# The 64 tail tokens first, rounded part and remainder side by side in one stationary

### What is the reference?

```python
# attention, 4 batches, 8 heads, 576 tokens, 64 channels a head -> x[4, 576, 512]
theta = x @ w_theta
zr, zi = x * np.cos(theta), x * np.sin(theta)
y = np.einsum('ts,bsd->btd', w_tok_r, zr) + np.einsum('ts,bsd->btd', w_tok_i, zi)
u = x + y
x = u + np.maximum(u @ w_ch, 0.0)
# then a gated block: w_in, normalise, w_spatial over tokens, gate, w_out
```

### What does the change do?

In batches 1 to 3 the tail is the first of the five tiles. Its stationary `tail_parts` has the rounded part of x in columns 0 to 63 and the remainder in 64 to 127. Each of four such stationaries meets w_theta's two parts, 8 products in all. The upper half of the bank then holds hi*w, the lower half lo*w; ScalarE copies the lower half to SBUF, VectorE adds it to the upper half, and the angle is made for 64 rows. The sine reads the same rows as the cosine. Batch 0 stays as it was. The product lo*lo, left out before, is in the tail's sum now.

```diff
--- before.py
+++ after.py
@@ -133,7 +133,7 @@
              ("rowmax", [P, 2, NJ], f32), ("den", [P, 2, NJ], f32), ("rden", [P, 2, NJ], f32)],
             pair("w_ch", KD, DM) + pair("u", KD, S) + [("vtail_hi", [P, 2, FF], f32r)])
         m |= region(
-            pair("xs", XS, KD, P) + [("xtail", [P, KD, P], f32)]
+            pair("xs", XS, KD, P) + [("xtail", [P, KD, P], f32), ("tail_parts", [P, KD, P], f32r)]
             + [("turns", [P, XS, DM], f32),
                ("trig", [P, NZ, DM], f32)],
             [("hT", [P, KD, S], f32)] + pair("o", KD, S) + [("v", [P, VS, FF], f32), ("result", [P, 2, DM], f32)]
@@ -150,7 +150,7 @@
         stage, bias = m["stage"], m["bias"]
         qk, vv, near, mask, probs, probsT = (m[n] for n in ("qk", "vv", "near", "mask", "probs", "probsT"))
         rowmax, den, rden = (m[n] for n in ("rowmax", "den", "rden"))
-        xtail, turns, trig = (m[n] for n in ("xtail", "turns", "trig"))
+        xtail, tail_parts, turns, trig = (m[n] for n in ("xtail", "tail_parts", "turns", "trig"))
         hT, v, result = m["hT"], m["v"], m["result"]
 
         def parts(name):
@@ -186,6 +186,7 @@
             sem(n) for n in ("scored", "max_ready", "centered_ready", "exp_ready", "sum_ready", "den_ready", "rden_ready",
                              "probs_ready", "probs_turned", "probsT_ready"))
         values_mixed, xT_ready = sem("values_mixed"), sem("xT_ready")
+        lower_ready, summed = sem("lower_ready"), sem("summed")
         xtail_ready, xs_hi_ready, xs_lo_ready, theta_done, x_turned = (
             sem(n) for n in ("xtail_ready", "xs_hi_ready", "xs_lo_ready", "theta_done", "x_turned"))
         whole_ready, turns_ready, abs_ready, trig_ready, z_ready, z_hi_ready, z_lo_ready = (
@@ -348,8 +349,13 @@
         def bank(key):
             return psum[:, bank_of[key][0], :]
 
-        def rows(s):
-            return P if s < FULL else TAIL
+        def place(b, nth):
+
+            return (nth + FULL) % NS if b else nth
+
+        def halved(b, nth):
+
+            return b > 0 and place(b, nth) == FULL
 
         def tokens(n):
             return slice(n * HALF, (n + 1) * HALF)
@@ -503,9 +509,14 @@
                 nc.scalar.copy(xtail[:, :, :].rearrange("p c (a t) -> p c a t", a=2),
                                       xT[:, :, b, FULL * P:S][:, :, None, :].to_broadcast([P, KD, 2, TAIL])).then_inc(xtail_ready, 1)
 
-            def x_hi(b, s):
-                n = b * NS + s
+            def x_hi(b, nth):
+                n, s = b * NS + nth, place(b, nth)
                 act.wait_ge(xT_ready, x_here(b, s))
+                if halved(b, nth):
+                    if b > 1:
+                        act.wait_ge(theta_done, n - NS + 1)
+                    nc.scalar.copy(tail_parts[:, :, 0:TAIL], xT[:, :, b, FULL * P:S]).then_inc(xs_hi_ready, 1)
+                    return
                 if n >= XS:
                     act.wait_ge(theta_done, n - XS + 1)
                 if s == FULL:
@@ -515,16 +526,23 @@
                     src = xT[:, :, b, s * P:(s + 1) * P]
                 nc.scalar.copy(xs[0][:, n % XS], src).then_inc(xs_hi_ready, 1)
 
+            def lower_half(n):
+
+                act.wait_ge(theta_done, n + 1)
+                nc.scalar.copy(turns[0:TAIL, n % XS, :], bank(("theta", n))[TAIL:P, :]).then_inc(lower_ready, 1)
+
             def sines(n):
-                b, s = divmod(n, NS)
+                b, nth = divmod(n, NS)
+                s = place(b, nth)
                 act.wait_ge(turns_ready, n + 1)
                 if b:
                     act.wait_ge(z_lo_ready, splits(b - 1, KD - 1))
 
                 cos_rows, sin_rows = (slice(0, P), slice(0, P)) if s < FULL else (slice(0, TAIL), slice(TAIL, P))
+                angle_rows = cos_rows if halved(b, nth) else sin_rows
                 cos_at, sin_at = (s, FULL + s) if s < FULL else (2 * FULL, 2 * FULL)
                 nc.scalar.activation(trig[cos_rows, cos_at, :], turns[cos_rows, n % XS, :], ACT.Abs).then_inc(abs_ready, 1)
-                nc.scalar.activation(trig[sin_rows, sin_at, :], turns[sin_rows, n % XS, :], ACT.Sin, scale=TWO_PI)
+                nc.scalar.activation(trig[sin_rows, sin_at, :], turns[angle_rows, n % XS, :], ACT.Sin, scale=TWO_PI)
                 act.wait_ge(abs_ready, n + 1)
                 nc.scalar.activation(trig[cos_rows, cos_at, :], trig[cos_rows, cos_at, :], ACT.Sin, scale=-TWO_PI,
                                      bias=half_pi[cos_rows, :]).then_inc(trig_ready, 1)
@@ -648,6 +666,8 @@
                         x_tail(b)
                     if s + XS < NS:
                         x_hi(b, s + XS)
+                    if halved(b, s):
+                        lower_half(b * NS + s)
                     sines(b * NS + s)
                 if what == "table":
                     nc.scalar.activation(warm[:, :], half_pi[:, :], ACT.Sin)
@@ -710,28 +730,37 @@
 
             def angle(n):
 
-                theta = bank(("theta", n))[:, :]
+                b, nth = divmod(n, NS)
+                upto = TAIL if halved(b, nth) else P
+                theta, here = bank(("theta", n))[0:upto, :], turns[0:upto, n % XS, :]
                 dve.wait_ge(theta_done, n + 1)
                 if n >= XS:
                     dve.wait_ge(trig_ready, n - XS + 1)
-                whole = turns[:, n % XS, :].bitcast(i32)
+                if halved(b, nth):
+                    dve.wait_ge(lower_ready, b)
+                    nc.vector.tensor_tensor(theta, theta, here, ALU.add).then_inc(summed, 1)
+                    dve.wait_ge(summed, b)
+                whole = here.bitcast(i32)
                 nc.vector.tensor_scalar(whole, theta, TURN, None, ALU.mult).then_inc(whole_ready, 1)
                 dve.wait_ge(whole_ready, n + 1)
-                nc.vector.scalar_tensor_tensor(out=turns[:, n % XS, :], in0=theta, scalar=TURN, in1=whole,
+                nc.vector.scalar_tensor_tensor(out=here, in0=theta, scalar=TURN, in1=whole,
                                                op0=ALU.mult, op1=ALU.subtract).then_inc(turns_ready, 1)
 
             def rotate(n):
 
-                zs = z_planes(trig, n % NS)
+                zs = z_planes(trig, place(*divmod(n, NS)))
                 dve.wait_ge(trig_ready, n + 1)
                 dve.wait_ge(x_turned, n + 1)
                 nc.vector.tensor_tensor(zs, bank(("x", n))[:, None, :].to_broadcast(list(zs.shape)), zs, ALU.mult).then_inc(z_ready, 1)
 
             def x_lo(n):
-                b, s = divmod(n, NS)
+                b, nth = divmod(n, NS)
+                s, hi, lo = place(b, nth), xs[0][:, n % XS], xs[1][:, n % XS]
                 src = xT[:, :, b, s * P:(s + 1) * P] if s < FULL else xtail[:, :, :]
+                if halved(b, nth):
+                    src, hi, lo = xT[:, :, b, FULL * P:S], tail_parts[:, :, 0:TAIL], tail_parts[:, :, TAIL:P]
                 dve.wait_ge(xs_hi_ready, n + 1)
-                nc.vector.tensor_tensor(xs[1][:, n % XS], src, xs[0][:, n % XS].bitcast(f32), ALU.subtract).then_inc(xs_lo_ready, 1)
+                nc.vector.tensor_tensor(lo, src, hi.bitcast(f32), ALU.subtract).then_inc(xs_lo_ready, 1)
 
             def z_lo(b, j):
                 dve.wait_ge(z_hi_ready, split_at(b, j) + 1)
@@ -933,15 +962,25 @@
 
             every = slice(None)
 
-            def tile(b, s):
-                n = b * NS + s
+            def tile(b, nth):
+                n = b * NS + nth
                 out = free(("theta", n))
                 pe.wait_ge(xs_lo_ready, n + 1)
+                if halved(b, nth):
+
+                    for k in range(KD):
+                        for i in range(2):
+                            last = nc.tensor.matmul(out[:, :], tail_parts[:, k, :], W["theta"][i][:, k, :],
+                                                    start=(k == 0 and i == 0), stop=(k == KD - 1 and i == 1))
+                    last.then_inc(theta_done, 1)
+                    return
                 product(out[:, :], [(both(xs, every, n % XS, k, every), both(W["theta"], every, k, every))
                                     for k in range(KD)]).then_inc(theta_done, 1)
 
-            def turn_x(b, s):
-                n = b * NS + s
+            def turn_x(b, nth):
+                n, s = b * NS + nth, place(b, nth)
+                if halved(b, nth):
+                    pe.wait_ge(xtail_ready, b + 1)
                 out = free(("x", n))
                 for c in range(KD):
                     src = xT[:, c, b, s * P:(s + 1) * P] if s < FULL else xtail[:, c, :]
```

### What did one profiled run look like?

The page is one execution under the profiler, slowest core; times in us unless marked ns, Lnnn a source line. Parts: engine busy times, 40 slices in busy tenths (PEclk is TensorE's granted clock), DMA queues, the critical chain, the costliest instruction groups (busy, mean ns, idle before and its releaser), DMA issues.

```text
span 526.0 us, 10135 instructions
## 1 busy us (share of the span) xinstructions
PE 509.7 (97%) x4281; PEld 461.9 (88%) x4281; DVE 272.3 (52%) x507; ACT 228.2 (43%) x401; POOL 96.3 (18%) x67
## 2 busy tenths in 40 slices
PE   8879989999999999999999999999999999999996
PEld 4758888889989998899999899898998989989995
DVE  5889458566666414685316726156160462806260
ACT  2788715457553644762006552323233036224221
POOL 1576913017300460313005000000000000000000
PEclk9899999999999999999999999999999999999999
DMA  8896245005400100203004000200002000020002
GB/s 292 263 264 186 82 134 173 2 1 166 135 2 0 47 24 1 80 2 81 1 0 155 24 1 0 81 2 0 1 1 98 3 2 0 1 82 0 1 7 94
DMA packets 14285, 32.73 MB, mean 62 GB/s; under 512 B 1696, under 2 KB 2080, under 8 KB 14240
## 3 DMA queue, kind: packets, MB, share of 16 engines
q1 hardware_dynamic: 13952, 31.79, 20.2%
q10 hardware_dynamic: 288, 0.30, 0.2%
HBM read 27.36 MB, written 4.72 MB: 61 GB/s over the span
## 4 chain that ended last, share of the span: by engine, by line
PE 91%; DVE 3%; DMA 3%; POOL 1%; ACT 1%; issue 0%; DVEq 0%
PE psum L918 27%; PE psum L920 26%; PE psum L919 26%; PE psum L910 3%; PE psum L897 2%; PE psum L884 2%; DMA vv<-v_dram 2%; PE psum L1004 2%; PE psum L948 1%; DVE probs L683 1%; DVE rowmax L679 1%; PE psum L877 1%; DMA near<-near_dram 1%; POOL z_lo L458 1%; DVE den L688 1%; POOL probs L447 0%
## 5 line engine op out<-in xcount | busy, mean ns | idle before, releaser
L918 PE MATMUL psum<-w_tok_hi,z_hi 128*128 128x288 f32 x288 | 87.2, 303 | 2.3 <-POOL z_lo L458 1.1
L919 PE MATMUL psum<-w_tok_lo,z_hi 128*128 128x288 f32 x288 | 84.8, 294 | 0.0
L920 PE MATMUL psum<-w_tok_hi,z_lo 128*128 128x288 f32 x288 | 84.8, 294 | 0.0
L918 PEld LDWEIGHTS psum<-w_tok_hi,z_hi 128*128 128x128 f32 x288 | 54.0, 188 | 3.9 <-issue 1.4
L919 PEld LDWEIGHTS psum<-w_tok_lo,z_hi 128*128 128x128 f32 x288 | 54.1, 188 | 0.0
L920 PEld LDWEIGHTS psum<-w_tok_hi,z_lo 128*128 128x128 f32 x288 | 54.0, 188 | 0.0
L458 POOL TENSOR_TENSOR z_lo<-trig,z_hi 128x1152 fp32r<-128x1152 f32 (+2 forms) x13 | 32.1, 2473 | 60.0 <-ACT z_hi L536 59.9
L745 DVE TENSOR_TENSOR xT<-psum,xT 128x288 f32<-128x288 f32 x32 | 14.5, 455 | 50.6 <-PE psum L920 50.6
L918 PE MATMUL psum<-w_sp_hi,vn_hi 128*128 128x288 f32 x128 | 38.5, 301 | 0.0
L919 PE MATMUL psum<-w_sp_lo,vn_hi 128*128 128x288 f32 x128 | 37.7, 295 | 0.0
L919 PE MATMUL psum<-o_lo,w_in_hi 128*128 128x288 f32 x128 | 37.7, 295 | 0.0
(11 more groups left out here) (147 smaller groups left out, 1225.1 us busy)
## 6 DMA issues: line engine op xcount, KB each, us to landing
qk<-qk_dram SPq DMA_DIRECT2D x24, 416.0 KB, 4.2
vv<-v_dram SPq DMA_DIRECT2D x24, 288.0 KB, 4.4
stage<-w_dram SPq DMA_DIRECT2D x20, 256.0 KB, 3.0
out_dram<-result SPq DMA_DIRECT2D x16, 256.0 KB, 2.0
stage<-w_dram SPq DMA_DIRECT2D x14, 288.0 KB, 6.6
out_dram<-result SPq DMA_DIRECT2D x4, 128.0 KB, 2.3
bias<-w_dram SPq DMA_DIRECT2D x1, 288.0 KB, 2.8
near<-near_dram ACTq DMA_DIRECT2D x1, 224.0 KB, 4.1
```

Of the source, the lines that this page charges most:

```text
L918: nc.tensor.matmul(out, sh, mh, start=(first and i == 0), stop=False)
L919: nc.tensor.matmul(out, sh, ml, start=False, stop=False)
L920: last = nc.tensor.matmul(out, sl, mh, start=False, stop=(final and i == len(steps) - 1))
```

### What were the times without the change?

| | |
|---|---|
| median of 3 runs | 525.84 us |
| the profiled execution's own time | 527.78 us |
| its span | 526.0 us |
| TensorE matmul busy | 509.7 us (97%) |
| VectorE busy | 272.3 us (52%) |
| ScalarE busy | 228.2 us (43%) |
| GpSimd busy | 96.3 us (18%) |
| chain that ended last, share of TensorE | 91% |

### Faster or slower?

The edit hardly moved the run time (-0.25%).

The changed kernel takes 524.59 us (median of 22 runs, 523.92 to 526.17) beside 526.0 us (median of 22, 525.12 to 527.9) for the kernel before on the same chips. The ratio is 0.9975, with a 95% interval of 0.9966 to 0.9983: 0.9 to 1.8 us of 526 less, in the middle 1.3. As a share this is 0.25% less, between 0.17% and 0.34%: the change is faster beyond the scatter, but whether by more than 0.2% the interval leaves open.

The account below looks back on a forecast made before the run. TensorE, busy 97% of the span, was taken to set the time: 2.7 us less for twelve products, plus two bank waits of 0.6, makes -1.5 us, from 525.8 to 524.3 us, range 523.0 to 525.3.

Parts of the forecast that it names:

- twelve products less: Theta on TensorE, batches 1 to 3: four products fewer in each batch take away 2.7 us of TensorE's own work.
- two new waits for a PSUM bank: Token mix behind theta, batches 1 and 2: TensorE waits about 0.6 us in each for VectorE to free theta's bank.
- 0.228 us for a 128x512 product: Theta's products on TensorE: each is worth 0.228 us of pace, though its own record says 0.39.
- the chain itself: Theta to angle, first tile: ScalarE copies x (0.55) and lower half (0.6), then three VectorE passes 0.72 apart, ending at 151.4.
- its upper side: Bank wait in batches 1 and 2: up to 1.2 us better if the copy is out of the way sooner.
- Batch 3 does not wait: Token mix in batch 3: no bank wait expected, as all eight banks go round.
- way to the slower side: Batches 1 and 2: later z and 1.1 us later sines hold up GpSimd's attention work, some 1 us each, giving 526.4.
- nothing else on TensorE changes: TensorE outside theta's removed products: no other change in its work, so no further gain or loss was counted.
- The forecast's 0.3 in each of them: Batches 1 and 2: net gain of each, four products at 0.228 us less a bank wait of about 0.6 us.
- its 0.9 in batch 3: Batch 3: four products fewer at 0.228 us each and no bank wait, 0.9 us less.

### Why was the prediction right, and where the 1.3 us come from?

The forecast was 524.3 us for 524.59 measured, and 1.5 us less for 1.3 (0.9 to 1.8) measured. The main cause is what it named: TensorE has twelve products less, worth 2.7 us, and two new waits for a PSUM bank take back 1.4 of them. That the remainder came out so near to the forecast is partly luck: two terms that it did not have, 0.5 us more gained ahead of theta and 0.6 us lost later, nearly cancel.

**A product is worth the time between two starts.** The forecast took 0.228 us for a 128x512 product, from one start to the next, and not the 0.39 us of its record. The trace agrees: eight products took 1.82 us. Taken from the record, the gain would have come out at 12 x 0.39 = 4.7 us. The Trainium skill gives N/2.4 + 2.5 ns for an isolated product, 216 ns at 512 columns, and 131 ns for a sustained stream (page "TensorE: Matmul & The Clock Gate", section "Back-to-back issue gap"). The first is near the 228 ns measured here, the second is not reached.

**The wait for the bank.** In batches 1 and 2 the banks go round in a ring of three, and the token mix behind the first transposes takes over theta's bank from VectorE. The forecast expected it to wait 0.6 us, because ScalarE prepares the fourth tile's x before it copies the lower half and VectorE makes three passes for two. The chain that ended last in the changed kernel's batch 1 has these links in this order (columns: start us, us, what; "issue" is the time of the fourth tile's x on ScalarE):

```profile
89.99 1.85 PE psum L973 x8
91.99 0.58 issue
92.57 0.59 ACT turns L532
93.28 0.70 DVE psum L741
94.00 0.69 DVE turns L744
94.72 0.69 DVE turns L746
95.46 0.40 PE psum L947
```

With the copy put ahead of the fourth tile's x, the mix followed theta's first product by 4.93 us for 5.62, and the two batches together were 1.40 us shorter. With the copy made twice it was 6.2 us, and the two batches 1.21 us longer. So the wait is 0.70 us each time, 0.1 more than forecast. It is paid in full, and it is set by what ScalarE does ahead of the sum. The forecast had the chain itself nearly exact: VectorE's last pass was to end 5.55 us behind theta's first product (151.4 - 145.85), and it ended 5.56 us behind it (148.28 - 142.72). So was its upper side: with the wait gone the kernel was to be up to 1.2 us better, and the two batches were 1.40 us shorter.

**Batch 3 does not wait.** There the banks go round in a ring of eight, and the mix started 0.66 us before VectorE had read theta's bank for the last time (204.26 and 204.92). The stretch from theta's first product to the transposes was 4.57 us for 5.45, with or without batches 1 and 2 changed, and 4.56 with the copy doubled. This agrees with the Trainium skill (page "Perfetto Trace Analysis", section "Optimization Strategy"), by which the same gap repeating on the engine that should be saturated can mean too little room in SBUF or PSUM for the next tile: with three banks the gap is there, with eight it is not. No run changed the number of banks alone.

**The order by itself is worth nothing.** With the tail first but twelve products, theta of batch 1 to theta of batch 3 took 110.22 us for 110.23. The forecast's way to the slower side, that the later z or the later sines hold up attention's work on GpSimd, did not occur: from the mix behind batch 1's transposes to the last product of the mix ahead of batch 2's theta it is 47.12 us for 47.09, and between batches 2 and 3, counted the same way, 50.87 for 50.85.

**What was missed, in both directions.** The forecast said that nothing else on TensorE changes. But in the kernel before, the first theta product of batches 1 and 2 starts 0.31 us after the last product of the mix ahead. The engine's weight load (PEld) stood idle for 0.23 us before it, for nothing that the profile shows, and the second product follows 0.31 us behind:

```profile
145.54 0.29 PE L920 MATMUL psum<-w_tok_hi,z_lo 128*128 128x288 f32 x1
145.82 0.19 PEld L918 LDWEIGHTS psum<-w_theta_hi,xs_hi 128*128 128x128 f32 x1 [0.23 <-issue]
146.16 0.40 PE L919 MATMUL psum<-w_theta_lo,xs_hi 128*128 128x512 f32 x1
```

With the halved stationary it is 0.14 and 0.23. That is 0.25 us more gained in each of the two batches. With the tail first but twelve products the two distances were 0.29 to 0.31 again, so it comes with the twelve-product tile and not with the order; why it does is open. Against it, behind theta of batch 3 the changed kernel is 0.6 us longer (522.3 - 203.91 = 318.39 for 526.0 - 208.21 = 317.79). All of it stands at one place, where TensorE takes up the remainder of the second block's tail. First the kernel before:

```profile
292.25 0.39 PE L920 MATMUL psum<-w_in_hi,o_lo 128*128 128x512 f32 x1
292.49 0.47 PE L918 MATMUL psum<-w_in_hi,otail_hi 128*128 128x512 f32 x1
```

and the changed kernel:

```profile
287.95 0.39 PE L949 MATMUL psum<-w_in_hi,o_lo 128*128 128x512 f32 x1
288.81 0.47 PE L947 MATMUL psum<-w_in_hi,otail_hi 128*128 128x512 f32 x1 [0.47 <-DVE otail_lo L798]
```

Between the two starts lie 0.86 us for 0.24. TensorE came there 4.3 us sooner than in the profiled execution before, but GpSimd's split of w_spatial, which waits for a load of weights, began only 3.7 us sooner (278.55 for 282.27). So VectorE's subtraction ahead of that remainder fell further into GpSimd's last piece. The kernel before and the changed one:

```profile
287.81 1.44 POOL L454 TENSOR_TENSOR w_sp_lo<-stage,w_sp_hi 128x576 fp32r<-128x576 f32 x1
288.46 2.01 DVE L756 TENSOR_TENSOR u_lo<-xT,u_hi 128x1152 fp32r<-128x1152 f32 x1 [0.79 <-ACT u_hi L555]
...
284.11 1.47 POOL L460 TENSOR_TENSOR w_sp_lo<-stage,w_sp_hi 128x576 fp32r<-128x576 f32 x1
284.15 2.64 DVE L785 TENSOR_TENSOR u_lo<-xT,u_hi 128x1152 fp32r<-128x1152 f32 x1 [0.79 <-ACT u_hi L573]
```

The two run side by side for 0.79 us before and for 1.43 us after, and the subtraction takes 2.01 and 2.64 us; the next one of the same size, with GpSimd done, takes 1.35 in both. In all six traces it is longer than 1.35 by the time side by side less about 0.13. No run moved GpSimd's piece alone. The wait was there in all four kernels with the halved tile in batch 3 (0.3 to 0.5 us of idle time) and in neither of the two without. Why the load did not come forward as far as TensorE did stays open.

**The sum, from the traces.** From the last product of the mix ahead of theta to the mix behind it or, in batch 3, to the transposes:

| | before | after | gained |
|---|---|---|---|
| batch 1 | 6.23 | 5.77 | 0.46 |
| batch 2 | 6.23 | 5.76 | 0.47 |
| batch 3 | 5.59 | 4.70 | 0.89 |
| from there to the end | 317.79 | 318.39 | -0.60 |

The sum is 1.2 us, for 1.3 measured, and it is what the two spans leave when the 2.53 us ahead are taken off. In batches 1 and 2 it is 0.91 for the products, 0.25 for the gap ahead, less 0.70 for the wait. The forecast's 0.3 in each of them was 0.15 too little, and its 0.9 in batch 3 was right there but 0.6 of it was given back later.

This sum is that of one trace of each kernel. In three other kernels with the halved tile, measured together on another occasion, the same stretches add up to less than the measured gain. Beside the kernel before, and among runs with a granted clock of 0.999 or more, the one with the copy put first was 3.6 us faster where its stretches give 2.7, the one with the change in batch 3 alone 1.5 for 0.2, and the one with the doubled copy 1.0 for 0.3. What the other 0.7 to 1.3 us are is not shown.

### What carries over to other kernels?

Work taken off the engine that sets the time also brings forward the moment at which it needs the next buffer, while a detour through other engines puts off the moment at which that buffer is free. Both shifts count against the slack. Here VectorE was done with the bank 1.46 us before TensorE needed it (150.31 and 151.77); TensorE came 0.99 us sooner (4.93 us behind theta's first product where nothing held it up, for 5.92), VectorE was done 1.10 later (5.56 for 4.46), and a wait of 0.7 came of it. It could be had back by moving one call, as the copy that the long chain waits for stood behind one that nobody waited for yet. With the two swapped the two batches then took 1.40 us less, and that kernel 522.88 us beside 526.95 (526.50 among runs with a granted clock of 0.999 or more).

### What did the runs show of the hardware?

VectorE's pass from theta to whole turns took 0.68 us over 64 partitions and 0.68 to 0.69 over 128, both 512 elements long, and ScalarE's absolute value 0.63 us over either. To halve the rows saved nothing in these operations. VectorE's subtraction of 1152 elements took 1.35 us alone and 2.64 us where a GpSimd subtraction ran beside it for 1.43 us. And the granted clock moved single profiled executions by more than the change did. Three of the six had a stretch of 20 us at 0.91 within their first 40 us, and reached the last product ahead of batch 1's theta at 91.4 to 92.2 us; the three without reached it at 89.7 to 90.5. In the kernel with two copies it was also 0.61 over 3 us, where it cost about 1.5 us.
